# Reordering ScalarE, Pool, TensorE and VectorE work in the first two token chunks of an attention and two-FFN kernel

### Which function is being tuned?

```python
# attention over pooled keys and values: batch 8, heads 8, seq 576, head_dim 64, pool 8
k_p = k.reshape(B, H, Sp, pool, D).mean(axis=3)
v_p = v.reshape(B, H, Sp, pool, D).mean(axis=3)
scores = scale * np.matmul(q, k_p.transpose(0, 1, 3, 2))
attn = softmax(scores)                       # with 1e-9 added to the sum
x = np.matmul(attn, v_p)                     # laid out as 4608 tokens x 512
# first FFN, 512 -> 2048 -> 512
h = x @ moe_w_in
g = np.where(h >= 1, h, np.where(h <= -1, 0.0, (h + 1) ** 2 / 4))
y = g @ moe_w_out
# second FFN, 512 -> 2048 -> 512
r = np.maximum(y @ moe2_w_in, 0.0)
out = (r * r) @ moe2_w_out
```

### Which lines change?

On Pool, `spread_keys(6)` moves in front of `values_low(5)` and `weights_low(9)`, `spread_keys(7)` in front of `values_low(6)`, and single `weights_low` calls change places with `values_low`. On ScalarE, `values_high(5)` moves from slot 5 to slot 4 and all of `values_high(5..7)` in front of the weight tiles of their slot; the weight tiles 10 to 15 and 2 move one place later. In the first chunk `values_high(0)` moves behind `probabilities(0)`. On VectorE, `keys(7)` moves from slot 8 to slot 6. On TensorE, `values(0)` moves in front of `transposes(1)`, and 22 more idle transposes (`keep_warm`) are issued: 18 in place of 10, 10 in place of 6, and 10 new ones in front of `values(0)`.

```diff
--- before.py
+++ after.py
@@ -645,21 +645,22 @@
             fold(5)
             values(5)
             weights_low(8)
+            spread_keys(6)
             values_low(5)
             weights_low(9)
-            spread_keys(6)
             fold(6)
             values(6)
             weights_low(10)
+            spread_keys(7)
+            values_low(6)
             weights_low(11)
-            values_low(6)
-            spread_keys(7)
             fold(7)
             values(7)
             weights_low(12)
+            weights_low(13)
             values_low(7)
-            for j in range(13, NF):
-                weights_low(j)
+            weights_low(14)
+            weights_low(15)
             pool.wait_ge(h_full, FIRST)
             for j in range(FIRST):
                 weights_low(j)
@@ -774,13 +775,14 @@
             pe.wait_ge(ident_made, 2)
             keep_warm(15)
             scores(0)
-            keep_warm(10)
+            keep_warm(18)
             scores(1)
             transposes(0)
-            keep_warm(6)
+            keep_warm(10)
             scores(2)
+            keep_warm(10)
+            values(0)
             transposes(1)
-            values(0)
             first_hidden(0, range(FIRST - 1))
             scores(3)
             transposes(2)
@@ -1054,9 +1056,10 @@
             act.wait_ge(mask_made, 6)
             exps(0)
             exps(1)
-            values_high(0)
             for a in range(3):
                 probabilities(a)
+                if a == 0:
+                    values_high(0)
                 for j in ((), (4, 5), (6,))[a]:
                     weights_high(j)
                 if a < 2:
@@ -1076,12 +1079,12 @@
             weights_high(8)
             for g in range(SLOTS):
                 slot(g)
-                for j in {4: (9, 10), 5: (11,), 6: (12, 13), 7: (14,), 8: (15,), 9: (0,), 10: (1,), 11: (2,),
+                for m, at_slot in ((5, 4), (6, 7), (7, 10)):
+                    if g == at_slot:
+                        values_high(m)
+                for j in {4: (9,), 5: (10,), 6: (11, 12), 7: (13,), 8: (14,), 9: (15,), 10: (0,), 11: (1, 2),
                           12: (3,)}.get(g, ()):
                     weights_high(j)
-                for m, at_slot in ((5, 5), (6, 7), (7, 10)):
-                    if g == at_slot:
-                        values_high(m)
 
             for n in range(6, ALL + 4):
                 if 7 <= n < ALL:
@@ -1367,7 +1370,7 @@
                     h = g_st[g % GST]
                     vec.scalar_tensor_tensor(h[:, :], h[:, :], 1.0, h_bank(g)[:, 0:H], ALU.min, ALU.max)\
                         .then_inc(g_made, 1)
-                for m, at_slot in ((6, 4), (7, 8)):
+                for m, at_slot in ((6, 4), (7, 6)):
                     if g == at_slot:
                         keys(m)
                 for n, at_slot in enumerate((17, 16, 15, 14, 9, 8)):
```

### Where does the old version spend its time?

The page is one execution under the profiler, slowest core; times in us unless marked ns, Lnnn a source line. Parts: engine busy times, 40 slices in busy tenths (PEclk is TensorE's granted clock), DMA queues, the critical chain, the costliest instruction groups (busy, mean ns, idle before and its releaser), DMA issues.

```text
span 1578.6 us, 25533 instructions
## 1 busy us (share of the span) xinstructions
PE 1563.1 (99%) x9151; PEld 1545.2 (98%) x9151; DVE 1146.7 (73%) x1883; ACT 861.5 (55%) x1608; POOL 248.1 (16%) x356
## 2 busy tenths in 40 slices
PE   7899999999999999999999999999999999999999
PEld 5899999999999999999999999999999999999999
DVE  7677667667666767867869776667667986876874
ACT  5777678777767644444445653444456643443442
POOL 7636438735500000000000000000000000000000
PEclk9999999999999999999999999999999999999999
DMA  8266469557637553344344642442448545245231
GB/s 280 91 220 227 168 208 323 203 188 231 208 116 224 177 171 119 121 160 139 103 160 136 249 143 100 161 146 95 160 154 285 195 154 190 78 141 188 88 119 41
DMA packets 173951, 262.80 MB, mean 166 GB/s; under 512 B 16640, under 2 KB 153856, under 8 KB 173824
## 3 DMA queue, kind: packets, MB, share of 16 engines
q1 hardware_dynamic: 173824, 261.16, 49.6%
HBM read 154.14 MB, written 106.95 MB: 165 GB/s over the span
## 4 chain that ended last, share of the span: by engine, by line
PE 94%; DVE 3%; issue 1%; ACT 1%; POOL 1%; DMA 1%; DVEq 0%; POOLq 0%; ACTq 0%
PE bank L852 42%; PE bank L725 24%; PE bank L875 22%; PE bank L685 2%; PE bank L696 1%; DVE gf L1287 1%; DVE b L1280 1%; PE bank L714 1%; PE bank L715 1%; PE bank L717 1%; PE bank L716 1%; DVE f_lo L1255 0%; PE bank L700 0%; ACT pT_rest L929 0%; DMA g_dram<-g_st 0%
## 5 line engine op out<-in xcount | busy, mean ns | idle before, releaser
L852 PE MATMUL bank<-gf,f_hi 128*128 128x384 f32 x2688 | 682.2, 334 | 0.5 <-DVE u_b L1297 0.4
L852 PEld LDWEIGHTS bank<-gf,f_hi 128*128 128x128 f32 x2688 | 485.1, 188 | 1.2 <-DVE u_b L1297 0.7
L852 PE MATMUL bank<-gf,f_lo 128*128 128x384 f32 x1344 | 448.9, 334 | 0.0
L988 ACT ACTIVATE gf<-b 128x768 fp32r<-128x768 f32 x336 | 278.6, 845 | 262.8 <-PE bank L852 174.1
L1287 DVE TENSOR_TENSOR gf<-b,gf 128x768 fp32r<-128x768 f32 x336 | 314.4, 951 | 43.4 <-ACT gf L988 43.4
L875 PE MATMUL bank<-xf,w_hi 128*128 128x384 f32 x1344 | 341.0, 334 | 0.0
L725 PE MATMUL bank<-x_hi,wi_hi 128*128 128x384 f32 x752 | 260.1, 346 | 0.5 <-DVE g_st L1368 0.5
L852 PEld LDWEIGHTS bank<-gf,f_lo 128*128 128x128 f32 x1344 | 252.3, 188 | 0.0
L725 PE MATMUL bank<-x_lo,wi_hi 128*128 128x384 f32 x752 | 252.2, 335 | 0.0
L725 PE MATMUL bank<-x_hi,wi_lo 128*128 128x384 f32 x752 | 252.2, 335 | 0.0
L875 PEld LDWEIGHTS bank<-xf,w_hi 128*128 128x128 f32 x1344 | 242.5, 188 | 0.0
(11 more groups left out here) (103 smaller groups left out, 1539.0 us busy)
## 6 DMA issues: line engine op xcount, KB each, us to landing
b<-g_dram SPq DMA_DIRECT2D x192, 384.0 KB, 4.3
g_dram<-g_st SPq DMA_DIRECT2D x192, 192.0 KB, 2.1
g_dram<-c_st SPq DMA_DIRECT2D x192, 192.0 KB, 1.9
s_dram<-su_s SPq DMA_DIRECT2D x24, 512.0 KB, 2.9
k_raw<-k SPq DMA_DIRECT2D x32, 288.0 KB, 3.6
q_sb<-q SPq DMA_DIRECT2D x48, 192.0 KB, 2.9
y_dram<-o_st SPq DMA_DIRECT2D x48, 192.0 KB, 1.9
x_raw<-y_dram SPq DMA_DIRECT2D x24, 384.0 KB, 4.9
```

What stands on the lines that cost most here:

```text
L852: last = mm(dst[:, 0:H], w[:, 2 * i + kt, cols], x[:, half, kt, :], start=q_ < 3 and i == 0 and kt == 0 and h == 0, stop=q_ >= 4 and i == ...
L988: copy(gf[layer][r % GRING][:, 0], unit_source(n)[:, 2 * i:2 * i + 2, :], ACT.Copy).then_inc(gf_hi, 1)
```

### How long did it take before?

| what | value |
|---|---|
| median of three runs | 1582.67 us |
| the profiled execution's own time | 1580.42 us |
| its span | 1578.6 us |
| PE busy | 1563.1 us (99%) |
| VectorE busy | 1146.7 us (73%) |
| ScalarE busy | 861.5 us (55%) |
| Pool busy | 248.1 us (16%) |
| PE's share of the chain that ended last | 94% |
| PE busy from 40 to 50 us | 8.91 us |
| PE busy from 50 to 60 us | 7.56 us |
| PE busy from 70 to 80 us | 10.00 us |
| granted TensorE clock, 0 to 200 us | 1.00 |

### What was predicted before the run?

The prediction took TensorE to bound the kernel, busy for 1563.1 of 1578.6 us. It summed 3.5 us of second-chunk gaps and 0.2 us in the first chunk to 3.7 us off: 1579.0 us, range 1577.3 to 1581.0.

### Did it help?

The edit hardly moved the run time (-0.48%).

| what | before | after |
|---|---|---|
| median of six runs | 1583.32 us | 1576.06 us |
| lowest and highest | 1582.25, 1585.23 us | 1575.96, 1576.21 us |
| the profiled execution's own time | 1580.42 us | 1576.08 us |
| its span | 1578.6 us | 1574.3 us |
| PE busy from 40 to 50 us | 8.91 us | 10.00 us |

The ratio is 0.9952, 95% interval 0.9940 to 0.9965: 7.3 us faster by the medians, where 3.7 us were forecast. Two things stand out in the table. The two profiled executions differ by 4.3 us only. And the kernel before never ran as fast in its six timed runs as in its profiled one, while the kernel after has all its runs within 0.13 us of the profiled one.

A forecast was written before the change was run, and what follows sets the result against it.

The forecast's parts named there:

- The mechanism in the second chunk: Second chunk: earlier key spreads on Pool and earlier pooled keys on VectorE end PE's waits, ScalarE no longer stalls; 3.5 us.
- three gaps on TensorE: Second chunk, before scores of pair 6, a value product and scores of pair 7: 1.09, 0.55, 1.88 us, all to go.
- no new gap: PE slots after the gaps keep their distance to ScalarE and VectorE; weight halves stay several microseconds ahead.
- The sum: 3.5 us from the second chunk's gaps plus 0.2 us from the first chunk: 3.7 us off, all on PE's path.
- the two shorter gaps: Second chunk on PE: 1.09 us before scores of pair 6, 0.55 us before a value product; both expected to go.
- the long gap: Second chunk on PE, before scores of pair 7: 1.88 us, behind a key spread waiting for VectorE's pooled keys; expected to go.
- The added idle transposes fill waiting time: First chunk on PE: the added idle transposes only fill waiting time, with VectorE, almost full, setting the pace; no gain assigned.
- The first chunk's reordering: First chunk: probabilities in front of the values' high half give back perhaps 0.2 us of PE's 1.5 us wait.
- The adverse case: First chunk delayed about 0.7 us for each of four pairs, late weight halves open 1.5 us: 1583.5 us; slower by over 0.2%: 0.03.

### Why was the prediction off?

**The mechanism in the second chunk was right.** The prediction said that three gaps on TensorE, in front of the scores of pairs 6 and 7 and of one value product, would close because Pool spreads the keys before it waits for values, VectorE pools keys 7 two slots earlier, and ScalarE no longer stalls on values 6. In the trace after, the three gaps are gone, the spread keys are ready 5 to 6 us ahead (they came at 41.25 and 48.49 us, where 42 and 48 were expected), no new gap appears, and what is won stays to the end: TensorE stands 4.35 us ahead at 54 us, and the second stage starts 4.38 us earlier.

**The gaps were sized too small.** The sum took the idle times that the timeline shows in brackets, 1.09, 0.55 and 1.88 us, 3.5 us in all. Measured by when the operations behind them start, in both traces, they were worth 1.32, 0.81 and 2.15 us (the steps between being 1.39 less 0.07 us won before, 2.20 less 1.39, 4.35 less 2.20), 4.3 us in all. The matmuls in front of a gap overlap in a full pipeline, 0.33 us long and 0.17 us apart, and the bracket begins at the modelled end of the last one. The step to the next start, not the bracket, is what is won back. A kernel with only the two shorter gaps back, 1.64 us by their brackets, took 1578.41 us for 1575.91 us, and its trace stands 2.51 us behind at the scores of pair 7. This error alone would not have taken the forecast out of its range: 1582.67 less 4.4 us is 1578.3 us.

**The main error: the forecast took for granted that the kernel before loses only its gaps.** It subtracted the gaps from a median of 1582.67 us, although the trace that showed the gaps was of an execution of 1580.42 us. It didn't ask what the 2.25 us between them were, and so its sum has no term for them. They are TensorE's clock. Over 61 runs of the kernel before, those with a mean granted clock of 1.000 took 1580.81 us on average, those with 0.998 took 1583.01 us and those with 0.996 took 1585.06 us; 53 of the 61 were below 1.000, and the trace that the forecast had was, by chance, of one that was not. No trace of the kernel before caught a fall. Two of near relatives did. With only the 22 added transposes, the clock was 0.50, or 1.2 GHz, from 60 to 62 us, just behind the long gap, with the matmul starts 0.32 us apart for 0.17, and that cost 1.45 us. With only the second chunk's part, it was 0.50 from 16 to 21 us, behind three idle stretches of 1.50, 0.93 and 1.52 us, and that left TensorE 2.39 us behind the kernel before at the first hidden slot (the first of the twelve-matmul groups of the FFN that stand behind the first chunk).

That idleness brings it down is shown by filling it: with 37 idle transposes more, 22 in the first chunk and 15 in the long gap, and nothing else changed, the kernel took 1580.11 us for 1583.09 us, with full clock in all 11 runs. The change closes the long gap and, with its transposes and the value products, fills most of the first chunk's idle stretches (0.54 and 0.49 us are left of 1.51, 0.94 and 1.52 us), and all 11 runs of the kernel after have full clock. So of the 7.3 us, 4.3 to 4.7 us are gaps (4.3 by the two traces, 4.7 by the mean of the full-clock runs of the kernel before, 1580.81 us, and of the runs of the kernel after, 1576.16 us), and the other 2.6 to 3.0 us are clock.

**"The added idle transposes fill waiting time"**, said the prediction, and gave them no worth. Alone they have almost none: 1582.10 us against 1582.61 us, since the clock still falls behind the long gap. With that gap closed the first chunk's part as a whole pays: the second chunk's part alone took 1577.83 us, with four of six runs at least 1.7 us slower than the two fastest, and the whole change took 1576.06 us. The two fastest runs without the first chunk's part, at 1575.84 and 1575.88 us, are as fast as the kernel after, so what the first chunk's part is worth is clock, and nothing else that these runs can tell. The transposes are not the only way to it: the kernel after without the 22 of them, the value products still moved, took 1576.23 us, with two of five runs at 0.999.

**The first chunk's reordering** was given 0.2 us. The first hidden slot behind the first chunk starts 0.07 us earlier, less than the 0.37 us between two executions of the kernel after (35.68 and 35.31 us), and with this part undone and the rest kept the kernel took 1576.30 us, which can't be told from the kernel after. VectorE is busy for 9.5 of 10 us there, which fits the prediction that it sets the pace; no run tests it.

**The adverse case**, value products and transposes that delay the first chunk by 0.7 us a pair and weight halves that come late, didn't come: the first hidden slot is no later, and in the trace after TensorE waits for no weight half. (Of the high halves of the weight tiles, 10, 11, 13 to 15, 0 and 1 come one slot later; 12 and 2 stay in their slot.) That weight halves can matter was seen with keys 7 pooled in slot 8: TensorE then waited 0.7 us for one, behind Pool's 6.44 us wait, and the kernel took 1578.50 us.

What stays open: how the first chunk's full clock divides between the transposes and the value products' place (each was undone alone in only five runs), why the clock falls in some executions of the same kernel and not in others, and why Pool is late near 280 us in the executions of the kernel after that take 1 us more (two of 11).

### What carries over to other kernels?

Compare the time of the profiled execution with the median before taking a base from it: if the median is higher, the profile shows the good case, and the mean granted clock of the single runs tells whether TensorE's clock makes the difference. A gap on a full TensorE is worth its length by the starts of the operations around it, and beyond that what the clock loses behind it; idle transposes in the gap are a cheap experiment that splits the two. A lead won at one place can end at the next wait for another engine: with one copy of a weight tile moved later on ScalarE, TensorE was 0.47 us ahead at 35 us and level again at 47 us. On an engine that works in written order, put what TensorE needs next in front of whatever waits for a third engine or a transfer.

### What was not expected of the hardware?

- The clock fell in a kernel whose TensorE is busy 99% of the time and whose longest idle stretch behind its first microseconds is 1.88 us. It fell in most executions, not in all (53 of 61 runs below 1.000), while the profile before happened to show none.
- It fell after TensorE had started again: the gap ended at 57.84 us, the granted clock was 1.00 up to 59 us and 0.50 from 60 to 62 us, with TensorE busy throughout.
- Two shorter gaps of 1.09 and 0.55 us, without the long one, cost no clock in eight runs. With a gap of 1.35 us and a wait of 0.7 us for a weight half, and without the others, two of 11 runs lost some; where, no trace shows.
- The wait for the landing of one store was 0.73 us in one kernel and none in another with the same code up to there, and 0.36 and 1.04 us in a second such pair; in the old order this came through ScalarE and Pool to TensorE.
